# Attention, routing and two feed-forward networks on one core: state products in four 64x64 tiles, a shorter opening and tail of attention, and one output block moved across a group boundary

## The chip, the cores and the metric

One core of a Trainium2 chip runs the whole program. The metric is the device time of one execution in microseconds, the median of several runs. TensorE (PE, with its weight loads as PEld), VectorE (DVE), ScalarE (ACT) and GpSimd (POOL) run their own programs and meet at semaphores; SyncE (SP) issues most transfers.

## The reference

```python
# attention: B=8, H=8, S=576, D=64, causal with a decay per head
scores = q @ k.T / sqrt(D);  ret = scores * gamma_h ** (i - j)  (i >= j)
x = (ret @ v), as 4608 tokens x 512
# routed network: one of 8 experts per token
logits = x @ w_gate + modality_bias[modality_id];  e = argmax(logits)
g = 1 / sum(exp(logits - max))
x[e == k] = g * (relu(x @ w1[k]) @ w2[k])        # 512 -> 1024 -> 512
# feed-forward network, 512 -> 2048 -> 512
out = relu(x @ w_in) ** 2 @ w_out
```

## The kernel before

**Attention.** The tokens go through in 36 tiles of 128 (`TILES`), in four pairs of sequences of nine tiles each (`PAIR`); n is the tile's number within its pair, n = 4 is the seam between two sequences. The decay is split into a factor of the query and one of the key, so what lies before a tile enters as a state: per head a 64x64 matrix, kept in `ps_state` by `add_state` and copied to `state_sb` by ACT's `next_state`. In `state_sb` two heads share a block-diagonal 128x128 matrix (two copies per tile, zeros between them), and `outputs` multiplies it with `q_t`, four products 128 rows deep. Tiles with n = 0 have no state. All attention products are fp32, and the profile shows each as two matmul records, one for each of two passes.

**TensorE's order in iteration t** (written out by hand): `scores(t)` in 64-row halves; `ranks(t-2)`, two small bf16 products that count tokens per expert; `transpose_x(t-1)`; `transpose_q(t+1)`, `transpose_k(t+1)`; `gate_logits(t-1)`, four products 32 columns wide at once; `add_state(t)`; `outputs(t)` (value products in 64-column halves, then the state products); `add_logits(t-1)`, one product with `pick`.

**VectorE's order**: `take_ranks(t-2)`, `mask_scores(t)`, `queries_t(t+1)`, `route_b(t-2)`, in the last 18 tiles half of a piece of the first expert's weights, `route_a(t-1)`. `route_a` is a chain of small operations from `logits` to `onehot`, which `ranks` needs. **ScalarE's order**: `x_rows(t-1)`, `keys_t(t+1)`, `logit_parts(t-1)`, `x_columns(t)`, `next_state(t)`, `softmax_sum(t-1)`. **GpSimd**: `scale_k` and `scatter(t)`, an indirect transfer of a tile's rows to `x_sorted`. **SyncE** loads q, k and v into a ring of five tiles; a load waits for `o_done` of the tile five before.

**Opening.** `decay_t` (queries' decay, transposed) is made from five blocks `spread`: ACT writes them, PE transposes them (`transpose_decay`), DVE copies them (`decay_columns`). Three stand ahead of `transpose_q(0)`, two behind `scores(0)`.

**Tail of attention.** After tile 35, `transpose_x(35)`, `ranks(34)`, `gate_logits(35)`, `add_logits(35)` and `ranks(35)` follow. SP loads the first expert's first two input tiles (`load_first_x`) when the scatters of tiles 0 to 33 have landed, then, once all counts are known (`pads_known`, behind `route_b(35)`) and all scatters have landed, stores padding rows, and only then loads input tile 2 (`load`). PE transposes input tile 0, does `expert_up(0)`, transposes tile 1, does `expert_up(1)`, transposes tile 2, and goes on.

**Experts** take 37 tiles. **The last network** runs in nine groups of 512 tokens (`GROUPS`), each in eight steps (`FPAIRS`) of a Strassen-like scheme: `up_b11` and `up_first` (products 256 wide), `up_last`, which waits for `c22_ready` from DVE's `second_sums`, and `down` (products 512 wide, three per 128 tokens j) into `PO[j]`. The end of a group and the start of the next read:

```python
down(g, c + 1, 0, range(4))
down(g, c + 1, 1, range(4))      # end of group g
up_first(g, 0)                   # of the next g
up_last(g, 0)
```

Of the kernel before, what the change touches and what calls it, by code (L numbers as in the profile page):

```python
# [9 lines left out]
ALU = mybir.AluOpType  # L10
# [4 lines left out]
P = 128  # L15
# [15 lines left out]
SURE = TILES  # L31
GROUP = 4 * P
# [55 lines left out]
def routed_network(nc, q, k, v, modality, w_gate, mod_bias, w1, w2, w_in, w_out, decay, out):  # L88
# [12 lines left out]
    w_gate_v = w_gate.rearrange("(k p) e -> p k e", p=P)  # L101
# [13 lines left out]
    with ExitStack() as ctx:  # L115
# [76 lines left out]
        state_sb = at("state_sb", 48, [P, HP, P])  # L192
# [46 lines left out]
        ps_qt, ps_kt, ps_sa, ps_sb, ps_o, ps_state, ps_xt, ps_route = bank  # L239
        PX, PH, PT, PY = bank[0], bank[1:3], bank[3:5], bank[5]  # L240
# [11 lines left out]
        decay_loaded = sem("decay_loaded")  # L252
# [18 lines left out]
        first_h, first_l = sem("first_h"), sem("first_l")  # L271

# [35 lines left out]
        POOL_SETUP, SETUP, ZEROED = 9 + KD, 12, RING + 2  # L308
# [32 lines left out]
        def states(t):  # L341

            return 2 * (t - t // PAIR)
# [5 lines left out]
        def _(sp):  # L349
# [47 lines left out]
            with sp.If(placed >= filled):  # L397
                for r in range(RING):
                    sp.wait_ge(scattered[r], 16 * len(range(r, TILES - 2, RING)))
                load_first_x(0)  # L400
                load_first_x(1)
# [114 lines left out]
        def _(pool):  # L516
# [19 lines left out]
            def scatter(t):  # L536
# [3 lines left out]
                pool.wait_ge(route_step, ROUTE * (t + 1))  # L540
# [64 lines left out]
        def _(act):  # L605
# [4 lines left out]
            act.wait_ge(s_pool0, 1)  # L610
            act.dma_start(wg_sb[:, :, 0:EXPERTS], w_gate_v).then_inc(s_setup_dma, 16)
# [27 lines left out]
            def softmax_sum(t):  # L639
                act.wait_ge(route_step, ROUTE * t + 3)  # L640
# [5 lines left out]
            def x_columns(t):  # L646
                act.wait_ge(o_done, t + 1)
                act.activation(xt_a[:].rearrange("p m i -> p (m i)"), ps_o[:], ACT.Copy).then_inc(xt_ready, 1)

            def next_state(t):  # L650

                act.wait_ge(state_done, states(t) // 2 + 1)
                act.wait_ge(o_done, t + 1)
                for w in range(2):
                    half = slice(w * HD, (w + 1) * HD)
                    act.activation(state_sb[half, :, half],
                                   ps_state[half, 0:HP * HD].rearrange("p (m d) -> p m d", m=HP), ACT.Copy)\
                       .then_inc(state_ready, 1)
# [4 lines left out]
            keys_t(0)  # L663
            act.wait_ge(zeroed, ZEROED)
            for t in range(TILES):
# [12 lines left out]
                if t > 0:  # L678
                    softmax_sum(t - 1)
            x_rows(TILES - 1)  # L680
            logit_parts(TILES - 1)
# [3 lines left out]
            def split_h(raw, high, ready):  # L685
                for m in range(PIECES):
                    part = slice(m * high.shape[1] // PIECES, (m + 1) * high.shape[1] // PIECES)
                    act.activation(high[:, part, :], raw[:, part, :], ACT.Copy).then_inc(ready, 1)

# [62 lines left out]
            x_t_high(0)  # L752
# [111 lines left out]
        def _(dve):  # L864
# [10 lines left out]
            def decay_columns(n):  # L875
# [3 lines left out]
                                (ps_xt, ps_route)[n % 2][:].rearrange("p (m i) -> p m i", m=HP)[:, :, 0:width])\  # L879
                   .then_inc(decay_t_ready, 1)  # L880
# [10 lines left out]
            dve.tensor_copy(ones16[:], ones[:]).then_inc(s_dve0, 1)  # L891
            dve.memset(step2[:], float(CAPT)).then_inc(s_dve0, 1)
            dve.wait_ge(s_dve0, 5)
# [9 lines left out]
            dve.wait_ge(s_dve0, 7)  # L903
            dve.tensor_copy(base[:], region[:]).then_inc(s_dve0, 1)
            for n in range(3):
                decay_columns(n)
            dve.wait_ge(decay_t_ready, 3)
            queries_t(0)
            dve.wait_ge(s_setup_dma, 48)
# [19 lines left out]
            def route_a(t):  # L929

                s0 = ROUTE * t
                dve.wait_ge(logits_done, t + 1)
                if t > 0:
                    dve.wait_ge(exp_done, t)
                    dve.wait_ge(route_step, s0)
                dve.tensor_tensor(logits[:], ps_route[:, 2 * P:2 * P + EXPERTS],  # L936
                                  bias_all[:, t, :], ALU.add).then_inc(route_step, 1)
                dve.wait_ge(route_step, s0 + 1)
                dve.reduce_max(top[:], logits[:], axis=AX.X).then_inc(route_step, 1)  # L939
                dve.wait_ge(route_step, s0 + 2)  # L940
# [4 lines left out]
                dve.wait_ge(route_step, s0 + 4)  # L945
                dve.reduce_max(chosen[:], first8[:], axis=AX.X).then_inc(route_step, 1)  # L946
                dve.wait_ge(route_step, s0 + 5)
# [8 lines left out]

            def route_b(t):

                r = t % RING

                s0 = ROUTE * t + ROUTE_A
                dve.wait_ge(route_step, s0 + 2)
                dve.tensor_tensor(place8m[:], place8[:], onehot[:, 0:EXPERTS], ALU.mult).then_inc(route_step, 1)
                dve.wait_ge(route_step, s0 + 3)
                dve.reduce_sum(place_f[:], place8m[:], axis=AX.X).then_inc(route_step, 1)
                dve.wait_ge(route_step, s0 + 4)
# [8 lines left out]
                dve.wait_ge(route_step, s0 + 7)  # L975
# [10 lines left out]
            def first_in_line(t):  # L986

                dve.wait_ge(route_step, ROUTE * t + ROUTE_A)
# [9 lines left out]
            for t in range(TILES):  # L998
                if t >= 2:
                    take_ranks(t - 2)  # L1000
                mask_scores(t)
                if t == 0:
                    decay_columns(3)
                    decay_columns(4)
                    dve.wait_ge(decay_t_ready, SPREADS)
                if t + 1 < TILES:
                    queries_t(t + 1)
                if t >= 2:
                    route_b(t - 2)
# [8 lines left out]
            dve.wait_ge(route_step, ROUTE * (TILES - 2) + ROUTE_A)  # L1018
            dve.tensor_copy(early[:], base[:]).then_inc(early_known, 1)
# [4 lines left out]
            route_b(TILES - 1)  # L1024
# [32 lines left out]

            dve.wait_ge(route_step, ROUTE * TILES)
# [4 lines left out]
            dve.wait_ge(first_l, 2 * KF)  # L1063
            dve.sem_inc(w1_l_ready, PIECES)
            dve.sem_inc(w2_l_ready, PIECES)
# [700 lines left out]
```

## Time and profile before

| | |
|---|---|
| median of 3 runs | 1483.55 us (1483.47 to 1483.79) |
| profiled execution | 1480.03 us, its span 1478.4 us |
| first scores to last outputs of attention | 10.97 to 218.9 us |
| PE, DVE, ACT busy | 98%, 56%, 37% of the span |
| mean granted TensorE clock | 0.997 |

The span runs from the first to the last instruction. The times of the trace below are of this one execution, counted from the span's start; the median of the runs is 3.52 us above its 1480.03 us.

### The profile page before, as it was taken

The page shows a single profiled execution, that of the slowest core. Times are in us where ns is not written, and L with a number is a line of the kernel's source. Part 1 is how long each engine was busy: PE and PEld are TensorE (multiplying, and loading weights), DVE is VectorE, ACT ScalarE, POOL GpSimd, SP SyncE. Part 2 cuts the span into 40 slices and gives each one's busy share as a digit, 9 for nine tenths or more (in the row PEclk, how much of TensorE's full clock was granted, in tenths as well). Part 3 has the DMA queues.
Part 4 walks back from the last instruction along what each step waited for, and adds up shares of the span by engine and source line. Part 5 has one row for each costly group of instructions (what it writes and reads, how often), then busy time and mean ns, then how long its engine had stood idle before and what let it go on. Part 6 is the DMA issues. An engine that isn't in the chain of part 4 may idle for free.

```text
span 1478.4 us, 28434 instructions
## 1 busy us (share of the span) xinstructions
PE 1444.8 (98%) x9921; PEld 1262.8 (85%) x9922; DVE 834.3 (56%) x1904; ACT 547.7 (37%) x1069; POOL 121.2 (8%) x139
## 2 busy tenths in 40 slices
PE   7999998999999999998999999999999999999999
PEld 6888877788888888887888989899898989989897
DVE  5667775732225322224887575665757566575754
ACT  4455552411113111112454343434434343343433
POOL 4333321100000000000000000000000000000000
PEclk9999998999999999999999999999999999999999
DMA  8889736511111111113313122131312213131211
GB/s 197 216 224 229 181 95 226 197 44 43 43 43 43 43 43 43 43 44 110 99 58 107 51 80 78 51 102 49 107 51 73 85 51 100 51 108 51 72 55 60
DMA packets 169774, 134.63 MB, mean 91 GB/s; under 512 B 119132, under 2 KB 127488, under 8 KB 169664
## 3 DMA queue, kind: packets, MB, share of 16 engines
q1 hardware_dynamic: 160848, 105.33, 25.4%
q0 software_dynamic: 7952, 27.68, 5.2%
q8 instruction: 71, 1.16, 0.3%
q14 instruction: 39, 0.32, 0.1%
q10 hardware_dynamic: 864, 0.14, 0.1%
HBM read 102.26 MB, written 30.85 MB: 90 GB/s over the span
## 4 chain that ended last, share of the span: by engine, by line
PE 91%; DVE 5%; issue 2%; DMA 1%; ACT 0%; SPq 0%; DVEq 0%; POOL 0%; POOLq 0%; ACTq 0%
PE bank L1388 84%; PE bank L1577 2%; PE bank L1414 1%; PE bank L1406 1%; PE bank L1438 1%; PE bank L1548 1%; PE bank L1619 1%; DVE onehot L948 1%; DVE logits L936 0%; DVE chosen L946 0%; DVE top L939 0%; DVE neg_max L941 0%; DVE first L943 0%; DMA x_sorted<-x_row,place_i 0%; DVE w_l L1127 0%
## 5 line engine op out<-in xcount | busy, mean ns | idle before, releaser
L1388 PEld LDWEIGHTS bank<-xs,w_up 128*128 128x128 f32 x3024 | 379.6, 191 | 20.2 <-issue 6.9
L1388 PE MATMUL bank<-xs,w_up 128*128 128x256 f32 x3024 | 387.1, 283 | 7.7 <-DVE sq L1270 3.3
L1388 PE MATMUL bank<-wout_h,sq_h 128*128 128x512 f32 x576 | 226.3, 393 | 0.0
L1388 PE MATMUL bank<-wout_l,sq_h 128*128 128x512 f32 x576 | 225.6, 392 | 0.0
L1388 PE MATMUL bank<-wout_h,sq_l 128*128 128x512 f32 x576 | 224.2, 389 | 0.0
L1274 DVE TENSOR_TENSOR sq_l<-sq,sq_h 128x512 fp32r<-128x512 f32 x144 | 99.6, 691 | 128.3 <-ACT sq_h L798 127.1
L798 ACT ACTIVATE sq_h<-sq 128x512 fp32r<-128x512 f32 x144 | 91.0, 632 | 138.5 <-DVE sq L1286 136.2
L1218 DVE TENSOR_TENSOR wout_l<-wout_raw,wout_h 128x512 fp32r<-128x512 f32 x144 | 99.4, 690 | 71.9 <-ACT wout_h L766 71.4
L1388 PEld LDWEIGHTS bank<-wout_h,sq_l 128*128 128x128 f32 x576 | 108.2, 188 | 23.5
L1388 PEld LDWEIGHTS bank<-wout_h,sq_h 128*128 128x128 f32 x576 | 108.7, 189 | 18.8
L1388 PEld LDWEIGHTS bank<-wout_l,sq_h 128*128 128x128 f32 x576 | 108.7, 189 | 17.5
L1388 PE MATMUL bank<-w_h,hidt_h 128*128 128x512 f32 x296 | 119.0, 402 | 3.7 <-DVE hidt_l L1132 3.7
L1388 PE MATMUL bank<-w_h,xt_h 128*128 128x512 f32 x296 | 119.9, 405 | 2.1 <-DVE xt_l L1028 2.1
L766 ACT ACTIVATE wout_h<-wout_raw 128x512 fp32r<-128x512 f32 x144 | 90.5, 629 | 71.7 <-PE bank L1388 71.4
L1388 PE MATMUL bank<-w_h,xt_l 128*128 128x512 f32 x296 | 116.6, 394 | 0.0
L1388 PE MATMUL bank<-w_l,xt_h 128*128 128x512 f32 x296 | 116.3, 393 | 0.0
L1388 PE MATMUL bank<-w_h,hidt_l 128*128 128x512 f32 x296 | 115.9, 392 | 0.0
L1388 PE MATMUL bank<-w_l,hidt_h 128*128 128x512 f32 x296 | 115.3, 390 | 0.0
L701 ACT ACTIVATE hidt_h<-bank 128x512 fp32r<-128x512 f32 x74 | 40.2, 595 | 176.6 <-PE bank L1577 172.1
L786 ACT ACTIVATE sq<-bank 128x256 f32<-128x256 f32 x72 | 27.6, 384 | 207.4 <-PE bank L1388 190.3
L1187 DVE TENSOR_SCALAR y_sb<-bank,meta 128x512 f32<-128x512 f32 x37 | 27.8, 750 | 132.7 <-PE bank L1388 132.7
L1033 DVE TENSOR_SCALAR hid<-bank 128x512 f32<-128x512 f32 x37 | 25.6, 691 | 124.5 <-PE bank L1388 124.5
(213 smaller groups left out, 2007.7 us busy)
## 6 DMA issues: line engine op xcount, KB each, us to landing
wout_raw<-in_moe_w_out SPq DMA_DIRECT2D x144, 256.0 KB, 2.6
x_in<-x_sorted SPq DMA_DIRECT2D x37, 260.0 KB, 2.6
y_in<-y_rows SPq DMA_DIRECT2D x36, 256.0 KB, 3.9
out<-y_in SPq DMA_DIRECT2D x36, 256.0 KB, 2.4
qkv<-in_k SPq DMA_DIRECT2D x32, 256.0 KB, 3.7
qkv<-in_q SPq DMA_DIRECT2D x32, 256.0 KB, 4.3
qkv<-in_v SPq DMA_DIRECT2D x32, 256.0 KB, 4.6
w_raw<-in_moe_w POOLq DMA_DIRECT2D x4, 2048.0 KB, 11.9
```

The lines of the kernel that those rows point to most:

```text
L701: act.activation(hidt_h[:, 4 * j:4 * j + 4, :].rearrange("p k i -> p (k i)"), PT[j][:], ACT.Copy)\
L766: act.activation(wout_h[:, s % 2, :], wout_raw[:, s % 2, :], ACT.Copy).then_inc(wout_h_ready, 1)
L786: act.activation(sq[:, C11, :], PXY[q % 2][0][:, 0:HALF], ACT.Relu).then_inc(relu_step, 1)
L798: act.activation(sq_h[:, q % 2, 2 * i:2 * i + 2, :], sq[:, 2 * i:2 * i + 2, :], ACT.Copy).then_inc(sq_h_ready, 1)
L948: dve.tensor_scalar(onehot[:, 0:EXPERTS], down8[:], chosen[:, 0:1], None, ALU.is_equal)\
L1033: dve.tensor_scalar(hid[:, 512:1024], PH[1][:], 0.0, None, ALU.max).then_inc(hid_ready[1], 1)
L1187: dve.tensor_scalar(y_sb[:, u, :], PY[:], meta[:, u, 1:2], None, ALU.mult).then_inc(y_ready, 1)
L1218: dve.tensor_tensor(wout_l[:, s % 2, :], wout_raw[:, s % 2, :], wout_h[:, s % 2, :], ALU.subtract)\
L1274: dve.tensor_tensor(sq_l[:, q % 2, 2 * i:2 * i + 2, :], sq[:, 2 * i:2 * i + 2, :], sq_h[:, q % 2, 2 * i:2 * i + 2, :], ALU.subtract).then_ ...
L1388: return nc.tensor.matmul(*args, skip_group_check=True, **kw)
L1406: ins = nc.tensor.transpose(ps_qt[:, m * P:(m + 1) * P], qkv[t % IN_RING][:, 0, m * P:(m + 1) * P], ident[:])
L1577: ins = nc.tensor.transpose(PT[j][:, m * P:(m + 1) * P], hid[:, c * P:(c + 1) * P], ident[:])
```

## The change

- The state of a head stays a 64x64 matrix: `state_sb` is [128, 4, 64], copied by one ACT operation. `outputs` uses it in eight 64x64 products, whose four places in the array (row half `hi`, column half `c`) follow one another. Outputs of heads with `hi` 0 go to bank `ps_o`, those with `hi` 1 to `ps_xt` (so `outputs(t)` also waits for `x_ready` of tile t-1), and `x_columns` becomes two operations of 256 columns. Each half of the value products waits only for its half of the mask.
- `add_logits(t-1)` stands between the value and the state products (n > 0).
- Opening: one decay block ahead of `transpose_q(0)`; the next behind `scores(0)`, the other three behind `transpose_k(1)`; ACT copies two of them ahead of `keys_t(1)`. The gate's weights are loaded behind `keys_t(0)`, as two transfers instead of one. ACT makes `ones16` instead of DVE.
- Tail: `gate_logits(35)`, `transpose_x(35)`, `add_logits(35)`, `ranks(34)`, `ranks(35)` on PE; on DVE `take_ranks(34)`, `own_place(34)`, `route_a(35)`, `route_b(34)`, `take_ranks(35)`, the two halves of the first input tile's split, and only then `own_place(35)` and `route_b(35)`. `load_first_x` waits for the scatters of tiles 0 to 31 (`COUNTED`). The first input tile is transposed and split in halves.
- Last network: the last `down` of a group leaves out j = 3, which follows `up_first` of the next group.

```diff
-                pe.wait_ge(scores_masked, 2 * t + 2)
                 pe.wait_ge(v_loaded[r], loaded(t))
                 if t > 0:
                     pe.wait_ge(xt_ready, t)
+                    pe.wait_ge(x_ready, t)
+                else:
+                    pe.wait_ge(decay_t_ready_a, 2)
...
+                for g, s, hi, head, to in each_head(((0, 0), (1, 0), (0, 1), (1, 1))):
+                    pe.wait_ge(scores_masked, 2 * t + 1 + hi)
+                    ins = mm(ps_oh[hi][to, g * P:(g + 1) * P], qkv[r][:, 2, head], scores_sb[:, hi, s, :],
+                             start=(g == 0), stop=True)
+                if t > 0 and n > 0:
+                    add_logits(t - 1)
                 if n > 0:
...
-                    for m in range(HP):
-                        ins = mm(ps_o[:, m * P:m * P + rows], state_sb[:, m, :], q_t[t % T_RING][:, m, 0:rows],
+                    for g, s, hi, head, to in each_head(((0, 0), (0, 1), (1, 0), (1, 1))):
+                        half = slice(hi * HD, (hi + 1) * HD)
+                        ins = mm(ps_oh[hi][to, g * P:g * P + rows], state_sb[half, s, :], q_t[t % T_RING][half, s, 0:rows],
                                  start=False, stop=True)
                 ins.then_inc(o_done, 1)
...
-            transpose_decay(0)
-            transpose_decay(1)
-            transpose_decay(2)
+            transpose_decay(0, ps_xt)
             transpose_q(0)
             transpose_k(0)
...
+                if t == 0:
+                    pe.wait_ge(decay_t_ready, 1)
+                    for n, ps in ((2, ps_o), (3, ps_xt), (4, ps_route)):
+                        transpose_decay(n, ps)
+
+                    pe.wait_ge(decay_t_ready, 2)
...
+            gate_logits(TILES - 1)
             transpose_x(TILES - 1)
+            add_logits(TILES - 1)
             ranks(TILES - 2)
-            gate_logits(TILES - 1)
-            add_logits(TILES - 1)
             ranks(TILES - 1)
...
             take_ranks(TILES - 2)
+            own_place(TILES - 2)
+            route_a(TILES - 1)
             route_b(TILES - 2)
-            route_a(TILES - 1)
             take_ranks(TILES - 1)
...
             dve.sem_inc(w2_l_ready, PIECES)
-            x_t_low(0)
+            first_x_t_low(0)
+            first_x_t_low(1)
+            dve.sem_inc(ext_l, 1)
+            own_place(TILES - 1)
+            route_b(TILES - 1)
...
                 up_first(g, 0)
+                if g > 0:
+                    down(g - 1, FPAIRS - 1, 1, [3])
                 up_last(g, 0)
...
-                down(g, c + 1, 1, range(4))
+                down(g, c + 1, 1, range(4 if g == GROUPS - 1 else 3))
```

## Rows read from the trace of the kernel before

**Rows 1.** The page: shares of the span in the chain that ended last, by engine.

```profile
PE 91%; DVE 5%; issue 2%; DMA 1%; ACT 0%; SPq 0%; DVEq 0%; POOL 0%; POOLq 0%; ACTq 0%
```

**Rows 2.** Timeline, tiles 15 and 16 (n = 6, 7): start, length, engine, operation, count [idle].

```profile
101.71 1.04 PE L1388 MATMUL bank<-scores_sb,qkv 128*64 128x128 f32 x16
...
102.68 1.16 PE L1388 MATMUL bank<-q_t,state_sb 128*128 128x128 f32 x8
...
103.89 0.97 PEld L1388 LDWEIGHTS bank<-q_t,k_t 64*128 64x128 f32 x16
...
104.00 0.17 DVE L936 TENSOR_TENSOR logits<-bank,bias_all 128x8 f32<-128x8 f32 x1 [1.57 <-PE bank L1388]
...
105.20 0.10 PEld L1388 LDWEIGHTS bank<-onehot,before 128*128 128x128 bf16 x1 [0.34 <-DVE onehot L948]
...
106.74 0.43 PE L1388 MATMUL bank<-xt_a,wg_sb 128*32 128x128 f32 x8
...
107.09 0.69 PE L1388 MATMUL bank<-qkv,k_s 128*64 128x64 f32 x16
...
109.79 0.97 PEld L1388 LDWEIGHTS bank<-q_t,k_t 64*128 64x128 f32 x16
```

**Rows 3.** Timeline, the end of tile 18 (n = 0, no state products).

```profile
118.95 1.05 PE L1388 MATMUL bank<-scores_sb,qkv 128*64 128x128 f32 x16
...
119.92 0.39 PE L1388 MATMUL bank<-pick,parts_sb 128*128 128x8 f32 x2
...
120.24 1.16 PE L1388 MATMUL bank<-q_t,k_t 64*128 64x128 f32 x16
```

**Rows 4.** Timeline of the opening.

```profile
5.23 1.94 PE L1397 MATMUL bank<-ident,spread 128*128 128x128 f32 x8 [5.23 <-ACT spread L614]
...
10.94 1.00 PEld L1388 LDWEIGHTS bank<-q_t,k_t 64*128 64x128 f32 x16 [1.15 <-DVE q_t L871]
...
12.06 0.86 PEld L1397 LDWEIGHTS bank<-ident,spread 128*128 128x128 f32 x8
...
15.45 1.16 PE L1388 MATMUL bank<-q_t,k_t 64*128 64x128 f32 x16
```

**Rows 5.** Chain that ended last, over the tail of attention: start, length, what.

```profile
218.95 0.61 ACT xt_a L648
...
222.22 0.18 DVE logits L936
...
225.92 4.87 DMA x_sorted<-x_row,place_i
...
240.95 2.62 DMA x_in<-x_sorted
...
243.61 0.65 PE bank L1548 x4
```

**Rows 6.** Timeline: the first product of the experts.

```profile
226.94 0.77 PE L1388 MATMUL bank<-w_h,xt_h 128*128 128x512 f32 x1 [1.46 <-DVE xt_l L1028]
```

**Rows 7.** Stretches: length, busy of PE, PEld, DVE, ACT, POOL, clock, DMA share, GB/s.

```profile
124.00:178.00 54.00, 52.66 (x728) 45.69 (x722) 39.38 (x168) 30.94 (x79) 19.03 (x19) 1.00 0.84 204
...
222.30:232.60 10.30, 7.17 (x19) 5.32 (x20) 8.08 (x36) 1.15 (x4) 1.94 (x2) 0.50 0.42 147
281.00:283.00 2.00, 0.24 (x3) 0.00 (x1) 2.00 (x3) 1.42 (x3) 0.46 (x2) 1.00 0.41 92
```

**Rows 8.** Timeline of a group boundary in the last network.

```profile
784.64 3.75 PE L1388 MATMUL bank<-xs,w_up 128*128 128x256 f32 x30
...
788.24 0.42 DVE L1270 TENSOR_TENSOR sq<-u_sb,bank 128x256 f32<-128x256 f32 x1
...
788.80 4.43 PE L1388 MATMUL bank<-xs,w_up 128*128 128x256 f32 x35 [0.41 <-DVE sq L1270]
```

**Rows 9.** Waits of TensorE after 700 us: us in total, times, longest.

```profile
PE bank L1388 <- DVE sq L1270: 3.3, 8, 0.4
```

**Rows 10.** Waits of SyncE's queue from 20 to 222 us.

```profile
SPq L359 <- PE bank L1388: 62.6, 25, 4.1
```

More of the change, by code:

```diff
@@ L31 @@
 SURE = TILES
+COUNTED = TILES - 4
 GROUP = 4 * P
@@ L307, in routed_network, with step_count @@
         ROUTE = ROUTE_A + ROUTE_B
-        POOL_SETUP, SETUP, ZEROED = 9 + KD, 12, RING + 2
+        POOL_SETUP, SETUP, ZEROED = 9 + KD, 11, RING + 2
+        STEP_ORDER = [(t, k) for t in range(TILES - 2) for k in range(ROUTE)]
+        STEP_ORDER += [(TILES - 2, k) for k in range(9)] + [(TILES - 1, k) for k in range(6)]
+        STEP_ORDER += [(TILES - 2, k) for k in range(9, ROUTE)] + [(TILES - 1, k) for k in range(6, ROUTE)]
+        STEP_AT = {step: i + 1 for i, step in enumerate(STEP_ORDER)}
+        def step_count(t, k):
+            return STEP_AT[t, k - 1]
         TABLE_FRONT, TABLE_STEPS = 19, 30
@@ L663, in _ @@
             keys_t(0)
+            act.wait_ge(s_pool0, 1)
+            for c in range(2):
+                act.dma_start(wg_sb[c * HD:(c + 1) * HD, :, 0:EXPERTS], w_gate_v[c]).then_inc(gate_loaded, 16)
+            decay_columns_a(2, ps_o)
+            decay_columns_a(3, ps_xt)
             act.wait_ge(zeroed, ZEROED)
@@ L902, in _ @@
                .then_inc(s_dve0, 1)
[L903 removed]
+            dve.wait_ge(s_dve0, 6)
             dve.tensor_copy(base[:], region[:]).then_inc(s_dve0, 1)
[L905 to L907 removed]
+            decay_columns(0, ps_xt)
+            dve.wait_ge(decay_t_ready, 1)
             queries_t(0)
[L909 removed]
+            dve.wait_ge(s_setup_dma, 32)
             dve.tensor_copy(mod_rows[:], mod_i[:, :, 0]).then_inc(mod_ready, 1)
@@ L1485, in outputs, with each_head @@
                     pe.wait_ge(xt_ready, t)
-                for m in range(HP):
-                    for w in range(2):
-                        half = slice(w * HD, (w + 1) * HD)
-                        head = slice(m * P + w * HD, m * P + (w + 1) * HD)
-                        ins = mm(ps_o[half, m * P:(m + 1) * P], qkv[r][:, 2, head], scores_sb[:, w, m, :],
-                                 start=(m == 0), stop=True)
+                    pe.wait_ge(x_ready, t)
+                else:
+                    pe.wait_ge(decay_t_ready_a, 2)
+                def each_head(order):
+                    for g, hi in order:
+                            for c in range(2):
+                                h = 2 * (g + 2 * c) + hi
+                                yield g, g + 2 * c, hi, slice(h * HD, (h + 1) * HD), slice(c * HD, (c + 1) * HD)
+                for g, s, hi, head, to in each_head(((0, 0), (1, 0), (0, 1), (1, 1))):
[4 more added lines that the diff above has]
+                    add_logits(t - 1)
                 if n > 0:
@@ L1544, in transpose_in @@
                 pe.wait_ge(x_in_loaded[u], 16 * (i + 1))
-                if not (isinstance(t, int) and t == 0):
-                    pe.wait_ge(ext_l, t)
+                if isinstance(t, int) and t == 0:
+                    pe.wait_ge(x_ready, TILES)
+                    for m in range(KD):
+                        ins = nc.tensor.transpose(PX_FIRST[m // 2][:, m % 2 * P:(m % 2 + 1) * P],
+                                                  x_in[:, u, m * P:(m + 1) * P], ident[:])
+                        if m % 2 == 1:
+                            ins.then_inc(first_x_half, 1)
+                    pe.sem_inc(ex_transposed, 1)
+                    return
+                pe.wait_ge(ext_l, t)
                 for m in range(KD):
```

150 lines of the change are left out of this document (86 added, 64 removed).

## The prediction

> **What bounds the kernel now.** I read the page first: the chain that ended last is 91% TensorE [rows 1], so an edit pays only where it takes time out of TensorE's own sequence or out of a wait of it. Then I read the timeline of attention, where most of the change lies. A full tile takes 109.79 - 103.89 = 5.90 us [rows 2], and in it TensorE runs from group to group except for one idle stretch of 0.34 us: after `scores` it waits for `onehot` before `ranks`. The reader should see what that wait is made of: `logits` starts at 104.00, 0.11 us after the next scores have begun, because `pick` was the last thing ahead of them, and six small VectorE operations later, 1.20 us on, `ranks` may load [rows 2]. Thirdly, the chain over the tail shows that what follows attention is not bound by TensorE: from `logits` of the last tile it goes to the last scatter (225.92), through the padding stores on SP's queue, to the load of input tile 2 (240.95), which TensorE meets at 243.61 [rows 5]. Last, at each group boundary of the last network TensorE waits for `c22_ready` [rows 8, 9].
>
> **State products.** From the first value product to the next scores a full tile takes 103.89 - 101.71 = 2.18 us [rows 2], an n = 0 tile 120.24 - 118.95 = 1.29 us [rows 3]. The four state products with their change of array shape thus cost 0.89 us. The new tile is an n = 0 tail with eight 64x64 products put behind `pick`. No row shows 64x64 tiles four at a time. The nearest is the gate: four products in four column strips, 107.09 - 106.74 = 0.35 us from their first to the next group's, a change of shape included [rows 2]. The state needs a second round of four; the value products take sixteen records, eight steps of two, in 0.97 us including one change, about 0.10 a step, so a round of two passes is 0.21 us. State: 0.35 + 0.21 = 0.56, call it 0.57. Gain 0.89 - 0.57 = 0.32 us. Bounds: no gain from four at a time means eight steps of 0.10 plus a change of 0.20, 0.97 us, a loss of 0.08; at best the cost falls to 0.42, two rounds and nothing for the change. I take 0.32, since the gate shows four strips at once and the scores show two row halves at once (eight products in 0.97 us). It applies to tiles 1 to 34 with n > 0: 31 tiles, 9.9 us.
>
> The timeline shows 102.68 - 101.71 = 0.97 us for eight steps, where 0.77 would do without a change [rows 2]. "Mode switching requires drain", says the Trainium skill (TensorEngine Tiling (Array Packing), Key Properties); the trace agrees, at about 0.2 us each. This speaks against the change: there is now one more switch in a tile (value, `pick`, state, scores). By the page's ideal of four tiles at once with no switch the state would take 0.42 us and the gain be 0.47.
>
> **Ranks.** `pick` now ends about 0.5 us ahead of the next scores instead of just at them, so `onehot` is ready 0.7 us after their start; the weight loads of the scores end at 0.97. Of the 0.34 us idle only the change of shape is left: at tile 0, where nothing is awaited, the same step takes 12.06 - 11.94 = 0.12 us [rows 4]. Gain 0.22 us. It holds where the iteration before has n > 0: iterations 2 to 34 without 10, 19 and 28, 30 in all, 6.6 us, and 0.2 more at iteration 2, whose wait was longer. In the 18 iterations with a weight piece VectorE is about 0.7 us busier, and by my count `onehot` still comes 0.1 to 0.3 us early; if not, 3 us of this go.
>
> **Costed at nothing in the steady tiles.** The outputs' copy becomes two operations of 256 columns, some 0.17 us more than one of 512; it runs under the next scores (0.97 us) and `ranks`, and would cost its 0.17 only if these were gone. The state's single copy gives 0.38 back. `x_ready` of the tile before has been there for over a microsecond. The masks are complete about 0.6 us before the value products.
>
> **Opening.** Two of three decay blocks leave the path to the first scores: eight transposes in 1.94 us [rows 4], so the scores start some 2.1 us earlier than 10.97. Between scores 0 and scores 1 TensorE now has two more blocks (two in 0.86 us there [rows 4]), and ACT, with two gate transfers to issue and two block copies of 0.6 us, comes to `keys_t(1)` about 1.5 us later, with `outputs(0)` waiting behind these copies: 4.48 us [rows 4] become about 5.5. Tile 1 then starts 1.0 us earlier. Bounds: 0 (the first products at half rate, as these transposes are) and 1.6. The gate weights come 9 us ahead of use.
>
> **Last tile.** The value products start at the first mask, and state and `ranks` save their 0.32 and 0.22: 0.9 us in all up to the last output.
>
> **Tail.** Here I follow the chain [rows 5]. It starts 3.3 us after the last output, with `logits` of tile 35 (222.22 against 218.9). The new order puts `add_logits(35)` ahead of `ranks(34)`, but VectorE's program has `take_ranks(34)` and `own_place(34)` ahead of `route_a(35)`, so `logits` comes at about +2.75, `onehot` at +4.0, `ranks(35)` and the transposes of input tile 0 (now loaded long before) at +4.1. Then VectorE does `route_b(34)`, `take_ranks(35)`, the two low halves (until +6.2) and only now `own_place(35)` and `route_b(35)`, another 0.9, to +7.1. Before, that ended at about +6.2, 0.8 us ahead of the last scatter at +7.0. So TensorE reaches the experts' first product at +5.9 instead of +8.0 (226.94 [rows 6]), and still meets input tile 2 at +24.7 + 0.9 = +25.6, since scatter, padding stores and load stand behind `route_b(35)`. The 2 us that TensorE gains become a wait there of nearly 3 us. Tail: 0.9 us lost, bounds 2 gained and 2 lost.
>
> **Group boundaries.** Thirty 256-wide products from 784.64 at 0.12 us end their starts at 788.12; the next could start at 788.24 and starts at 788.80, and its follower is 0.08 late too [rows 8]. The three moved 512-wide products (0.227 us each, 0.68) fill this; `c22` is ready at 788.66, when they would run until 788.92. Gain 0.68 - 0.12 + 0.08 = 0.64 us. Eight boundaries [rows 9]: 5.1 us. Moved past on VectorE's and SP's side: the copy of `PO[3]`, its store, and the weight loads behind it; VectorE comes to that copy at about 789.2, after the products' end, so none is later.
>
> **Sum.** 9.9 + 6.6 + 0.2 + 1.0 + 0.9 - 0.9 + 5.1 = 22.8 us. The profiled execution goes from 1480.03 to 1457.2, the median of runs, 3.52 us above it, from 1483.55 to **1460.7 us**.
>
> **Rivals.**
> - *The clock falls a second time* (25%). TensorE ran at a granted 0.50 from 222.3 to 232.6, after the thin tail of attention [rows 7]. The new wait for input tile 2 is a full stop of nearly 3 us. For: the tail before had some 3.4 us of sparse work and the clock fell. Against: 2 us stops such as 281 to 283 left it at 1.00 [rows 7]. A filled stretch of 10.3 us at half clock does the work of 5.15: 1465.8 us. The Trainium skill (TensorE: Matmul & The Clock Gate, Part 1) has the clock follow the engine's recent activity down to 1.2 GHz, which the fall to 0.50 agrees with.
> - *Two at a time, not four* (10%): 0.08 lost a tile instead of 0.32 gained, 31 x 0.40 = 12.4 us: 1473.1 us.
> - *Transfers bind in the tiles that also load weight pieces* (5%). The DMA share is 0.84 there [rows 7]; were 5.9 us a tile the floor, sixteen tiles would lose 0.54 each: 1469.3 us. Against: SP's queue waited 62.6 us for TensorE [rows 10], and the ring is five tiles deep.
> - *The chain of the tail follows `logits` instead* (5%): the halves cost nothing and the 2 us stay: about 1458 us.
> - *Slower: changing between row halves drains the array* (3%). The state products alternate `hi` every two. Four pairs two at a time (0.97) with three more switches of 0.20 and a slow first step after each come to 1.7 us in place of 0.57: 31 x 1.15 = 35.6 us, 1496.3 us. It decides from a state part of 0.57 + 22.8/31 = 1.31 us on. The scores, whose halves alternate without a gap, speak against it.
>
> **Chances and range.** My forecast has 50%; 2% are for anything else. What can be told from no change is about 0.2%, 3 us: faster 0.95, same 0.01, slower 0.04. With the terms' own bounds (opening, tail and ranks, some 3 us either way) the forecast lies between 1457 and 1464; the range reaches over the clock's fall and the transfers to 1470 and leaves the two-at-a-time case out.
>
> **What would show it.** Tiles of 5.36 us with n > 0 (5.90 before); matmul records of the state products in two groups of four starting together per pass; no idle before `ranks` but a switch; scores 1 at about 14.4 us; a stop of about 3 us before the transposes of input tile 2, and its load some 23 us after the last output; a granted clock of 1.00 after it; no wait for L1270 at boundaries, groups of 85.9 us after 86.5. Wrong would make it state products that take over 0.9 us, or a second stretch at 0.50.

## The result and the profile after

The changed kernel takes **1456.93 us** in the median of 4 runs (1455.82 to 1457.22), beside 1483.51 us of the kernel before on the same chip (4 runs, 1482.13 to 1483.79): ratio 0.9821, 95% interval [0.9804, 0.9838], so faster by 26.6 us. The forecast was faster, by 22.8 us; the time lies 3.8 us below the 1460.7 predicted and 0.07 us below the low end of the range. The two profiled executions differ by 22.8 us (1480.03 and 1457.22), as forecast to the tenth. That agreement is luck: its terms missed by up to 2 us each in opposite ways and cancelled. The profiled execution of before was also an unusually short one. Both are taken apart below.

The page of the changed kernel, shares in the chain that ended last, answers to [rows 1]: TensorE bounds the program more tightly than before.

```profile
PE 97%; DVE 1%; issue 1%; SPq 1%; ACT 0%; DMA 0%; ACTq 0%; DVEq 0%
```

Timeline of a tile with state products, the changed kernel (start, length, engine, operation, count), for [rows 2]:

```profile
196.05 1.05 PE L1433 MATMUL bank<-scores_sb,qkv 128*64 128x128 f32 x16
...
197.34 0.67 PE L1433 MATMUL bank<-q_t,state_sb 64*64 64x128 f32 x16
...
197.94 1.16 PE L1433 MATMUL bank<-q_t,k_t 64*128 64x128 f32 x16
...
198.36 0.23 DVE L975 TENSOR_SCALAR onehot<-down,chosen 128x8 bf16<-128x8 f32 x1
199.03 0.23 PE L1433 MATMUL bank<-onehot,before 128*128 128x128 bf16 x1
```

From the first value product to the next scores 1.89 us pass instead of 2.18. The state products take 197.94 - 197.34 = 0.60 us with their change of shape (0.57 forecast), and `onehot` is complete 0.44 us ahead of `ranks`, which shows no wait any more. Such a tile takes 5.39 us (5.36 forecast). The single records of a tile bear out what the forecast named as a sign: the sixteen state records start in four rounds of four. Within a round they start 7 ns apart, and the rounds follow each other after 0.16, 0.11 and 0.11 us. The value products start two at a time and the old 128x128 state products one at a time, also some 0.11 us apart. A round thus costs the same here whether it starts one, two or four products.

Timeline of the opening, the changed kernel, for [rows 4]:

```profile
13.15 1.83 PE L1440 MATMUL bank<-ident,spread 128*128 128x128 f32 x12
...
16.40 1.16 PE L1433 MATMUL bank<-q_t,k_t 64*128 64x128 f32 x16
```

The first scores start at 8.52 us, 2.45 us earlier (2.1 forecast), but those of tile 1 at 16.40 instead of 14.4. The granted clock rose to 1.00 at 10.7 us in the profile of before and at 13.9 us here.

The last tile has a wait that the forecast did not have. ACT copies the tokens of tile 34 out of the bank into which the new outputs go:

```profile
200.65 1.09 PE L1433 MATMUL bank<-scores_sb,qkv 128*64 128x128 f32 x16 [0.48 <-ACT x_row L643]
```

The chain that ended last over the tail, the changed kernel (start, length, what), for [rows 5]:

```profile
209.54 0.17 DVE pad_at L1111
...
223.77 2.90 DMA x_in<-x_sorted
226.71 0.66 PE bank L1616 x4
```

The scatter that bound before is gone from it. SP's chain of padding stores now hangs on `route_b(35)` and the copy `pad_at`. TensorE reaches the experts' first product 5.74 us after the last output (+5.9 forecast) and stops ahead of input tile 2 (2.47 us from one product's start to the next; nearly 3 forecast), but meets it at +24.05 instead of +25.6.

A group boundary in the last network, the changed kernel, for [rows 8]: the three moved products lie between the two runs of 256-wide ones, and after 690 us no wait of TensorE is left, where [rows 9] had eight.

```profile
766.19 3.75 PE L1433 MATMUL bank<-xs,w_up 128*128 128x256 f32 x30
...
769.78 0.40 PE L1433 MATMUL bank<-wout_h,sq_h 128*128 128x512 f32 x1
...
770.48 5.19 PE L1433 MATMUL bank<-xs,w_up 128*128 128x256 f32 x42
```

Last, a gain that the forecast did not have. In the experts' stage the kernel before has a stop of TensorE at 281 us. It starts at VectorE, whose copy of `meta` waits for an indirect transfer's landing; the split that makes `hidt_l` then comes late. Before:

```profile
272.68 0.17 DVE L1040 COPY meta<-x_in 128x8 f32<-128x8 f32 x1 [2.35 <-DMA y_rows<-y_sb,meta]
...
283.03 0.47 PE L1388 MATMUL bank<-w_h,hidt_h 128*128 128x512 f32 x1 [1.79 <-DVE hidt_l L1132]
```

And after, where the wait is short and TensorE has no stop:

```profile
253.98 0.17 DVE L1081 COPY meta<-x_in 128x8 f32<-128x8 f32 x1 [0.54 <-DMA y_rows<-y_sb,meta]
```

The two profiled executions by stage, in us after minus before: tiles 1 to 34, -16.62 (scores 1 to scores 35); opening, +0.95; last tile, -0.57; tail, -0.65; experts, -1.69; last network, -4.14. They sum to -22.72, the difference of the spans. The last network shows less than its groups save (eight times 0.63 us), because 3.4 us of its dense work ran at half clock from 682.9 us on and the profiled execution of before has no such stretch there.

### The profile page after: what moved, and what is told of

Same layout as the page of the kernel before. It is cut to its first block, busy times and chain, and to the rows that moved or that the text cites. A ratio compares the mean times of both kernels' runs of the same rounds, so it can differ in the third digit from the quotient of the medians.

```text
span 1455.6 us, 29001 instructions
## 1 busy us (share of the span) xinstructions
PE 1432.0 (98%) x10177; PEld 1249.2 (86%) x10178; DVE 833.3 (57%) x1902; ACT 535.5 (37%) x1077; POOL 121.0 (8%) x139
## 4 chain that ended last, share of the span: by engine, by line
PE 97%; DVE 1%; issue 1%; SPq 1%; ACT 0%; DMA 0%; ACTq 0%; DVEq 0%
PE bank L1433 89%; PE bank L1648 2%; PE bank L1457 1%; PE bank L1449 1%; PE bank L1479 1%; PE bank L1616 1%; PE bank L1690 1%; SPq L397 0%; DVE xs L1348 0%; PE bank L1440 0%; SPq L401 0%; DMA x_in<-x_sorted 0%; DMA x_sorted<-pad_rows 0%; PE bank L1779 0%; DVE onehot L975 0%
## 5 line engine op out<-in xcount | busy, mean ns | idle before, releaser
L1433 PEld LDWEIGHTS bank<-wout_l,sq_h 128*128 128x128 f32 x576 | 108.7, 189 | 17.2
```

Of the source, the lines that this page charges most:

```text
L1433: return nc.tensor.matmul(*args, skip_group_check=True, **kw)
```

## The experiments

**The same texts again.** Both kernels were run again, the kernel before four more times with a profile.

> The kernel before, unchanged, profiled once more. Theory A (the 3.5 us by which its profiled execution lay under its other runs come from waits whose length changes from run to run: the stretches at half clock, the landing of a scatter): a span of 1478 to 1483 us with the same tiles of 5.90 us and the same 86.5 us groups, and a different sum of half-clock stretches or of the waits for x_in and hidt_l at 240 to 285 us. Theory B (it is a fixed offset between a profiled and an unprofiled execution): profiled 3.5 us below the others again, with the same stretches.

> The changed kernel, unchanged, profiled once more. Theory A: the clock's rise in the opening, which came at 13.9 us in the first profile against 10.7 in that of before, moves by some microseconds, and tile 1 starts earlier than 16.4 us when it comes earlier; steady tiles 5.39 us as before. Theory B (the new opening itself keeps the clock low until 13.9 us): the rise stays at 13.9 us and tile 1 at 16.4 us.

> The changed kernel once more, as the standard of this call: 1456.8 to 1457.5 us, with scores of tile 1 between 13.9 and 16.5 us as the clock of PE rises early or late.

> The kernel before, one more profiled execution. Theory A: the 3 us lie in where the stretches at half clock fall, so profiled executions spread as the others do, 1479 to 1485, and one with a stretch of 3.4 us in dense work is longer by 1.2 to 1.7 us for each. Theory B: being profiled takes 3 us from this kernel, and the time is again 1480.0 to 1480.5.

> As the first look: by theory A anything from 1479 to 1485 with the half-clock stretches to explain it, by theory B 1480.0 to 1480.5.

> As the first look: by theory A anything from 1479 to 1485 with the half-clock stretches to explain it, by theory B 1480.0 to 1480.5.

Measured: before again, 1482.38 us in the median of 11 runs (1478.56 to 1484.94), ratio to the kernel before run beside it 0.9994 [0.9984, 1.0003]. Changed kernel again, 1457.07 us (5 runs, 0.9825 [0.9812, 0.9839]) and a third time 1457.05 us (5 runs, 0.9827 [0.9814, 0.9841]). The profiled executions, by stage, from the traces (us; "tile 2" is the first product behind the transposes of input tile 2; "half clock" lists the starts of stretches of 3.4 us at a granted 0.50 in dense work, without those that every execution has at the tail of attention; the last column is the end of the span less the start of the last product):

| execution | time | clock full at | scores 1 | scores 1 to tile 2 | to last network | last network | half clock | end |
|---|---|---|---|---|---|---|---|---|
| before | 1480.03 | 10.7 | 15.45 | 228.57 | 446.20 | 788.14 | none | 3.6 |
| before again | 1480.25 | 10.5 | 15.42 | 227.92 | 445.98 | 789.35 | 700 | 3.6 |
| before, third (`before_look_1`) | 1482.68 | 10.2 | 15.41 | 227.80 | 449.66 | 788.14 | 283, 686 | 3.6 |
| before, fourth (`before_look_2`) | 1484.71 | 14.4 | 17.00 | 227.50 | 447.90 | 790.74 | 284, 704 | 5.1 |
| before, fifth (`before_look_3`) | 1484.85 | 10.4 | 15.43 | 227.80 | 449.70 | 790.35 | 283, 686 | 5.8 |
| after | 1457.22 | 13.9 | 16.40 | 210.72 | 444.51 | 784.00 | 683 | 3.5 |
| after again | 1457.03 | 13.4 | 16.15 | 210.88 | 444.43 | 783.98 | 682 | 3.5 |
| after, third | 1456.12 | 8.5 | 13.88 | 210.44 | 446.06 | 784.15 | 664, 681 | 3.6 |

What follows: of the two theories on the profiled execution, A holds and B falls. The profiled time of one text spreads over 4.8 us, and the one that the forecast was built on is the lowest of five. The difference is made of stretches at half clock (1.6 to 1.8 us each in the experts' stage, 1.1 to 1.2 in the last network) and of the last store, whose landing took up to 4.2 us instead of 2.0. The stretches at 283 follow the stop of [rows 7] at 281 to 283, in three of the five executions. The same 3.6 us of TensorE in two of them (length, busy time and count of PE, PEld, DVE, ACT, POOL, clock, DMA share, GB/s), first before:

```profile
283.20:286.80 3.60, 3.60 (x17) 2.93 (x17) 3.53 (x11) 0.55 (x1) 0.47 (x1) 1.00 0.99 394
```

then the fifth execution, with 11 products in place of 17:

```profile
283.20:286.80 3.60, 3.60 (x11) 2.82 (x10) 3.49 (x10) 0.95 (x1) 0.07 (x1) 0.53 1.02 410
```

In the changed kernel the stop is not there in any of three executions, and none has a half-clock stretch at this point of its program. A second stretch, at 681 to 704 us, is not tied to this stop: four of the five executions of before and all three of the changed kernel have it. The medians of the profiled times, 1482.68 and 1457.03, differ by 25.7 us, which the interval of the measured ratio holds.

How much of it is the clock? Every execution has its mean granted clock on record. In the 18 traces of this case that mean follows the time at half clock after the first rise: 0.998 with 6.8 us of it, 0.993 with 20.4 us. Of the 69 executions of the kernel before that were recorded beside the experiments, 23 stand at 0.997 or 0.998, with a median of 1481.63 us, and 42 at 0.994 or 0.995, with a median of 1483.18 us. So the clock tells executions apart by some 1.5 us. The one that the forecast was built on stands at 0.997 and is still 1.6 us below the median of that group; only two of the 69 were as short. The late last store, seen in three of eight traces with the old attention, can be part of this rest; the rest as a whole was not settled.

**The moved output block alone.**

> The kernel before with only the last output block of a group moved into the next group. The sum of the prediction: eight boundaries of 0.64 us, 5.1 us faster, groups of 85.9 us instead of 86.5. Rival (the wait for c22 comes back behind the moved products, or the last up_last of the scheme waits longer): 0 to 2 us.

```diff
 # the kernel before
                 up_first(g, 0)
+                if g > 0:
+                    down(g - 1, FPAIRS - 1, 1, [3])
                 up_last(g, 0)
...
-                down(g, c + 1, 1, range(4))
+                down(g, c + 1, 1, range(4 if g == GROUPS - 1 else 3))
```

Measured: 1478.74 us (8 runs, 1477.88 to 1480.28), ratio 0.997 [0.9959, 0.998], -4.4 us. Groups of 85.89 us in place of 86.52. The part stands by itself.

**Which of two edits shortens a tile.** The changed kernel with the old place of `add_logits`, and the kernel before with the new one:

> The changed kernel with add_logits behind the state products, as before. Theory: the pick product then ends 0.67 us later, so the onehot copy and ranks follow later by nearly that and the wait ahead of ranks comes back: tiles of 5.39 us become 5.6, and 30 of them give +6.5 us, 1463.5. Rival: the wait was removed by the shorter state products alone (the pick is reached 0.3 us sooner in any order), and the time stays within 1.5 us of 1457.

> The kernel before with only add_logits moved ahead of its 128x128 state products. Theory: the 0.22 us wait ahead of ranks goes, tiles of 5.90 us become 5.68 to 5.75, so -4.5 to -6.6 us against the kernel before: 1476 to 1478.5. Rival: the wait moves to another reader of the same chain (scores or the copies of the bank), and the time stays within 1.5 us of the kernel before's 1482.5.

```diff
 # the changed kernel: pick_last
-                if t > 0 and n > 0:
-                    add_logits(t - 1)      # between value and state products
...
-                if t > 0 and n == 0:
+                if t > 0:
                     add_logits(t - 1)
```

```diff
 # the kernel before: pick_first
+                if t > 0 and n > 0:
+                    add_logits(t - 1)
                 if n > 0:
                     # 128x128 state products
...
-                if t > 0:
+                if t > 0 and t % PAIR == 0:
                     add_logits(t - 1)
```

Measured: `pick_last` 1463.86 us (4 runs, 1463.29 to 1464.42; ratio 0.9871 [0.9855, 0.9886]), tiles of 5.607 us. Its timeline has the old wait back in full:

```profile
101.77 0.10 PEld L1433 LDWEIGHTS bank<-onehot,before 128*128 128x128 bf16 x1 [0.34 <-DVE onehot L975]
```

`pick_first` 1477.20 us (6 runs, 1472.76 to 1479.79; ratio 0.9955 [0.9938, 0.9972]), tiles of 5.784 us:

```profile
101.59 1.05 PE L1388 MATMUL bank<-scores_sb,qkv 128*64 128x128 f32 x16
...
103.88 0.97 PEld L1388 LDWEIGHTS bank<-q_t,k_t 64*128 64x128 f32 x16
...
104.97 0.10 PEld L1388 LDWEIGHTS bank<-onehot,before 128*128 128x128 bf16 x1
```

Of the four times 5.90, 5.784, 5.607 and 5.39 us one reads both edits: the 64x64 products are worth 0.29 us with the old order, the place of `pick` 0.22 with the new products. In the kernel before the move also ends the wait (0.22), but gives only 0.12: the stretch from value products to scores grows from 2.18 to 2.29 us. So 0.10 of the 0.51 us exists only when both are made. The 5.7 us of `pick_first` in the medians are more than 30 tiles of 0.12 us explain. Its profile shows the stop at 281 us gone, VectorE's wait for the landing being 0.6 us there; that this makes up the difference is argued from the trace of one execution.

**Does the order of the four places matter?** In the changed kernel the four places follow one another. Here the four products of one row half come first (its two places, each twice), and then those of the other:

> The changed kernel with its eight state products in the order of the value products: first the four heads of row half 0, then those of row half 1, so that neighbours share their row half. If four 64x64 places run at once only when four neighbours differ in their place: the state part grows from about 0.60 us to about 1.0 us, tiles from 5.39 to 5.8 us, 31 tiles, 12 us slower than the changed kernel. Rival (the order of the products is of no account): as fast as the changed kernel.

```diff
-                    for g, s, hi, head, to in each_head(((0, 0), (0, 1), (1, 0), (1, 1))):
+                    for g, s, hi, head, to in each_head(((0, 0), (1, 0), (0, 1), (1, 1))):
                         half = slice(hi * HD, (hi + 1) * HD)
```

Measured: 1457.35 us (5 runs, 1454.86 to 1458.92), ratio 0.9821 [0.9807, 0.9836], the same as the changed kernel. My expectation fell. The state products take as long in either order, to 0.02 us, and the records show why: here too four of them start together, within 33 ns:

```profile
99.80 0.68 PE L1433 MATMUL bank<-q_t,state_sb 64*64 64x128 f32 x16
```

This run's profiled execution, 1458.52 us, shows something else. Its stop ahead of input tile 2 was 2.88 us from start to start, and the clock fell 1.4 us after work had gone on (columns as above):

```profile
226.10:229.50 3.40, 3.40 (x10) 2.63 (x9) 0.98 (x3) 0.00 (x0) 1.75 (x2) 0.50 0.53 128
```

The same happened in `counted_34_again` below, behind a stop of 2.49 us. From the first product behind the stop to the first of the next input tile these two took 7.96 and 7.76 us, all other traces with the new tail 6.3 to 6.4. So half clock followed the new stop in two of the eight traces that have it, and cost 1.4 to 1.6 us each time. The first of them has the tail of the changed kernel word for word, so its fall is one that the changed kernel can have too, though its own three traces do not show it.

**The opening undone.**

> The changed kernel with the decay blocks in their old order: blocks 0, 1 and 2 ahead of q's transposes, 3 and 4 behind the scores of tile 0, all five copied by DVE, outputs(0) waiting for all five. Theory: what the opening gives hangs on when PE's clock rises, and not on the order, so the scores of tile 0 start near 10.95 us, those of tile 1 near 15.5 if the clock rises near 10.5 (near 16.4 if it rises near 13.5), and the time is within 1 us of the changed kernel's 1457.0: 1456 to 1458. Rival: the new opening is worth the 2 us that its shorter chain has on paper, and this kernel takes 1459.

```diff
-            transpose_decay(0, ps_xt)
+            transpose_decay(0, ps_xt); transpose_decay(1, ps_route)
+            pe.wait_ge(decay_t_ready, 1)
+            transpose_decay(2, ps_xt)
             transpose_q(0)             # blocks 3 and 4 behind scores(0), all copied by DVE
```

Measured: 1458.01 us (5 runs, 1456.05 to 1458.26), ratio 0.9827 [0.9814, 0.9841], 1.0 us above the changed kernel's 1457.0 and inside the theory's range, though the rival's 1459 is as near as the theory's middle. The traces say more. Its scores of tile 0 start at 10.73 us and those of tile 1 at 17.08, with the clock full at 14.7. Sorted by when the clock rises, all 18 traces of both kernels and their variants fall into two pairs: early (7.7 to 10.7 us), scores 1 at 15.4 with the old opening (15.0 once) and 13.9 with the new; late (13.1 to 14.7), 17.0 to 17.2 with the old and 16.0 to 16.4 with the new. Within a pair the new opening is ahead by 1.1 to 1.5 us (early) or 0.6 to 1.1 (late). The clock is not quite equal within a pair: it rose up to 3 us later with the old opening than with the new. The nearest matches are 14.97 against 13.88 us (rises at 9.1 and 8.5) and 17.00 against 16.40 (rises at 14.4 and 13.9), so 1.1 and 0.6 us, and at a truly equal clock rather less. The third trace of the changed kernel, with an early rise, shows the same twelve transposes at full rate (1.47 us for 1.83) and the scores of tile 1 accordingly:

```profile
13.88 1.16 PE L1433 MATMUL bank<-q_t,k_t 64*128 64x128 f32 x16
```

The rise was early in two of nine traces with the new opening and in six of nine with the old one. This may be chance, or the thinner start; it was not settled.

**The wait on the scatters.** `COUNTED` put back in the changed kernel (twice), and the counterpart in the kernel before:

> The changed kernel with COUNTED = TILES - 2: the first input tiles of the experts wait for the scatters of tiles 0 to 33 instead of 0 to 31. Theory: those scatters have landed before the outputs of tile 35, so the first product starts at most 0.5 us later than at 208.4 us, PE still meets the third input tile at 226.7, and the time is unchanged, 1456.5 to 1457.5. Rival: the roughly 3 us by which the kernel before lies above its own profiled execution sit in this wait (its scatters land later when nothing is profiled), and this kernel takes 1459 to 1460 while its profiled execution shows nothing.

> The same text as counted_34, on another occasion beside the changed kernel. Theory: 2 to 4 us above the changed kernel of the same call in the median. Rival: the 3 us of the first time were one chip's, and both lie within 1 us.

> The kernel before, whose first two input tiles of the experts wait for the scatters of tiles 0 to 31 instead of 0 to 33 (with the count of tokens copied two tiles earlier). Theory, from the changed kernel with the wait put back to 0 to 33, which gave 1460.13 where 1457.0 is usual while its profiled execution showed 1457.1: outside a profiled execution the landing of scatter 33 comes late and costs about 3 us; the kernel before pays the same, so this kernel takes 1479 to 1480.5, near the 1480.2 that the profiled executions of the kernel before show, against 1482.9. Rival: the old tail has other work ahead of the first product and does not wait for scatter 33, so the time is within 1 us of the kernel before.

```diff
 # the changed kernel
-COUNTED = TILES - 4
+COUNTED = TILES - 2
 # the kernel before: before_counted_32
-                    sp.wait_ge(scattered[r], 16 * len(range(r, TILES - 2, RING)))
+                    sp.wait_ge(scattered[r], 16 * len(range(r, TILES - 4, RING)))
...
+                if t == TILES - 3:      # instead of behind the loop
+                    dve.wait_ge(route_step, ROUTE * (t - 2) + ROUTE_A + 2)
+                    dve.tensor_copy(early[:], base[:]).then_inc(early_known, 1)
```

Measured: 1460.13 us (4 runs, 1457.11 to 1461.92; 0.985 [0.9834, 0.9866]) and 1458.38 us (5 runs, 1457.92 to 1459.94; 0.9832 [0.9819, 0.9846]), 1.3 us above the changed kernel run beside it; `before_counted_32` 1482.28 us (12 runs, 1476.78 to 1485.03; 0.9994 [0.9982, 1.0007]), no change. The chain of `counted_34` over the tail shows the price. Scatter 33 lands, only then input tile 0 is loaded, its two halves are split, and `route_b(35)` stands behind them:

```profile
202.31 2.74 DMA x_sorted<-x_row,place_i
...
210.83 0.17 DVE pad_at L1111
```

In the order of the kernel before `route_b(35)` does not stand behind that input tile, so the wait costs it nothing. My theory, which laid the missing 3 us on this wait, fell. The trace shows 1.3 us for the wait (TensorE meets input tile 2 at +25.4 instead of +24.05), as the second run does. Of the first run's 3 us the rest is not explained; its profiled execution, 1457.11 us, stands at a clock of 0.998, the other three at 0.993 and 0.995.

**What binds the tail.** The changed kernel with `route_b(35)` ahead of the two low halves, and with the whole old handling of the first input tile (`COUNTED` too):

> The changed kernel with own_place(35), route_b(35) and the copies of the counts ahead of the two low halves of the first input tile. Theory: SP's chain of padding stores sets when PE goes on with input tile 2, so its start 1.4 us earlier brings the load of that tile forward by 1.3 us, while the first product comes 0.9 us later into the wait: 1.3 us less than the changed kernel of the same call, 1455.7. Rival: the load then meets the last scatter's landing or an unchanged PE, and the time is within 0.5 us of the changed kernel.

> The changed kernel with the experts' first input tile as before: loaded behind the scatters of tiles 0 to 33, transposed into one bank, one high copy and one low copy, with route_b(35) and the counts' copies ahead of the low copy. Theory: only SP's chain behind route_b(35) counts, which comes as early as in the variant with route_b first, so the third input tile is met some 1 us earlier than in the changed kernel although the first product comes later, and the time is 1456 to 1458. Rival: the new handling of the input tile is what takes 3 us out of the unprofiled executions; then this takes 1459 to 1461.

```diff
 # route_first; old_input also has one copy in place of the halves
-            first_x_t_low(0)
-            first_x_t_low(1)
-            dve.sem_inc(ext_l, 1)
             own_place(TILES - 1)
             route_b(TILES - 1)
             ...                        # pad_at
+            first_x_t_low(0)
+            first_x_t_low(1)
+            dve.sem_inc(ext_l, 1)
```

Measured: 1457.16 us (5 runs, 1454.79 to 1457.51; 0.9817 [0.9803, 0.9831]) and 1456.74 us (5 runs, 1454.81 to 1456.87; 0.9819 [0.9806, 0.9833]). The chain of `route_first` is earlier as expected, `pad_at` at 208.02 for 209.54 and the load at 222.29 for 223.77:

```profile
222.29 2.88 DMA x_in<-x_sorted
```

But its stage from input tile 2 to the last network takes 446.16 us, 1.65 more, with the clock at half from 665.3 to 668.8 us; the 1.5 us do not show in the median, 1457.16 us beside 1457.05 of the changed kernel. The expectation, 1.3 us faster, fell. In `old_input` TensorE has no stop at all ahead of input tile 2: its own work, started later, fills the time. The halves and the earlier load are thus worth nothing measurable, and no version tried is faster than the changed kernel by more than its runs tell.

## Why the prediction was right and where it was wrong

**State products: right.** 0.60 us instead of 0.57; 0.29 a tile where 0.32 was forecast. That the gate's four strips could price the four 64x64 places held, and the two-at-a-time rival and the drain between row halves (the slower rival) did not occur in either order: four start together in both. The Trainium skill (TensorEngine Tiling (Array Packing), Key Properties) says of tiles that different ones run independently; the two orders with equal time agree.

**Ranks: right.** 0.22 us a tile, with `onehot` 0.4 us early in tiles with a weight piece too (0.1 to 0.3 by the forecast's count), and it returns in full when `pick` is put back. State and ranks together gave 16.62 us over tiles 1 to 34 against 16.7.

**Group boundaries: right.** 0.63 us times eight, and -4.4 us measured alone (-3.0 to -6.1 by its interval). The profiled pair shows only -4.14, for the half-clock stretch at 683 us. The forecast had named a second stretch at 0.50 as a sign of being wrong; it is there, though not behind input tile 2, and costs 1.1 to 1.2 us.

**Opening: a term mis-sized.** Forecast -1.0, in the profiles +0.95. The working took TensorE's rate from one trace in which the clock rose at 10.7 us. With rises as near as the traces offer, the term is -0.6 (late) or -1.1 (early); the profiled pair compares an early rise with a late one. The Trainium skill (TensorE: Matmul & The Clock Gate, Part 1) says that the gate's rhythm does not start anew with the kernel, so the point of the rise varies between runs, by some 500 ns either way. That it varies agrees; the rises here lie between 7.7 and 14.7 us, far wider than that, and the measurement decides.

**Last tile: mis-sized.** -0.57 for -0.9, by the wait of 0.48 us for ACT's copy. "`x_ready` of the tile before has been there for over a microsecond" was true for steady tiles, not for the last.

**Tail: the chain was right, its length not.** Forecast +0.9, in the profiles -0.65. SP's stores do hang on `route_b(35)`, which ended at +6.84 us (+7.1 forecast). But the forecast kept the old distance from there to the load. In the profile of before it was the last scatter, 4.87 us in landing [rows 5], that held SP up for 1.9 us (0.8 us in the second execution of before, where it landed in 3.8 us); now it landed within 3.2 us, 0.2 us after SP had come to this wait, and the chain does not pass through it. Among the other executions of before, the way from scores 1 to tile 2 is 0.7 to 1.1 us shorter than in the one profiled; against their 227.80 us and the tiles' 17.2 us, the tail comes to +0.1.

**Experts: missing.** Costed at nothing, -1.69 us in the profiles: the stop at 281 us was read in [rows 7] as a fact of the kernel, and it is not there in the changed kernel nor in `pick_first`. That the shifted transfers do it is argued, not shown.

**The step that failed** is the last of the sum: "the median of runs, 3.52 us above it, from 1483.55 to 1460.7 us". The offset was carried over as if it belonged to the metric. It belonged to one execution of the kernel before: the changed kernel's profiled 1457.22 us lies 0.29 us above its median, and 3.52 + 0.29 is the 3.8 us by which the forecast missed. Two things are known of the 3.52 us. That execution had no half-clock stretch in dense work, behind the stop at 281 to 283 us or later, while the usual one has: some 1.5 us by the medians at either clock reading. The remaining 2 us or so are open, but for late last stores in some executions. Of the clock's part, the stretch behind the stop at 281 us is a cost that the changed kernel does not have; the one at 681 to 704 us is common to both. The rival on the clock used the same execution as evidence: "Against: 2 us stops such as 281 to 283 left it at 1.00". In three of five executions it did not, and behind the new stop ahead of input tile 2, where the rival expected the fall, it came in two of eight traces, 3.4 us long and not 10.3. A forecast for the median would have had to count the stop at 281 us and the half clock behind it as gain, and to take the offset as uncertain by its whole size. What is shown is where the executions differ. Not shown is why the landing ahead of that stop is late in some kernels only (VectorE's wait is 2.1 to 2.7 us in the traces of the kernel before and of two of its variants, 0.5 to 0.8 in the other eleven), nor why the last store landed late in three of eight traces with the old attention and in none of ten with the new.

## What to carry to other kernels

Before a difference of traces is carried over to medians, look at where the profiled time lies among the other runs: part of an offset can be events of single executions (a clock that fell behind a stop, a late landing), and a change can remove their cause. Price a short edit ahead of the clock's rise at both rates. Two edits on one wait should be costed together and apart, as here 0.12 us alone became 0.22 beside the other.

## What the runs showed of the hardware

- Eight 64x64 products (16 records) in four places took 0.60 us with their change of shape, whether the four places followed one another or one row half came first (to 0.02 us). Their records started in rounds of four, 0.11 us apart after the first, the same step as for rounds of two 128x64 or single 128x128 products.
- The granted clock was full between 7.7 and 14.7 us from the start, in the same two groups for all kernels, which moved the start of tile 1 by 1.6 to 2.5 us.
- Of seven stops at 281 us, from one product's start to the next, those of 2.10, 2.20, 2.35 and 2.43 us were followed by half clock and those of 1.83, 2.00 and 2.06 were not. Ahead of input tile 2, stops of 2.49 and 2.88 us were followed by it and those of 2.21 to 2.23, 2.47, 2.96 and 3.03 us were not, so the length alone does not decide.
- A last store of 256 KB landed 2.0 us after its issue in 15 traces, and 3.5 to 4.2 us after it in three.
